# The usual path as the branch's first body, a flag made earlier in its slot, nested last tiles and a drain in each GpSimd tile

## The diff under test

The test of the branch is turned round: the usual path is the first body, and the recomputation is in Else. The tiles' loop and the last tiles are no longer common code; each of the two bodies has its own copy. The last tiles are nested, so that the first one that isn't used goes to its own drain, from which the engine leaves all levels. GpSimd's scatter of tile j-1 moves from the end of tile j-1 to the start of tile j, followed by `pool.drain()`; the very last scatter is in GpSimd's drain(n), with a semaphore of its own, for which SyncE waits behind the branch. The matmul over the violations moves to the end of slot 110 on TensorE, and the comparison that makes the flag moves ahead of slot 111's leak on VectorE.

```diff
-        def last_tiles(eng, n, body, drain):
-            for j in range(NT, MT):
-                with eng.If(n > j):
-                    body(j)
-                if drain:
-                    with eng.Else():
-                        if j == NT:
-                            drain(j)
-                        else:
-                            with eng.If(n > j - 1):
-                                drain(j)
-            if drain:
-                with eng.If(n > MT - 1):
-                    drain(MT)
+        def last_tiles(eng, n, body, drain, j=NT):
+            if j == MT:
+                return drain(j)
+            with eng.If(n > j):
+                body(j)
+                last_tiles(eng, n, body, drain, j + 1)
+            with eng.Else():
+                drain(j)
...
@@ SyncE (the other engines' branches are changed in the same way)
+            def all_tiles():
+                n_used = used_tiles(sp)
+                tiles(sp, step)
+                last_tiles(sp, n_used, lambda j: step(j, j % 2, j // 2), drain)
...
-            with sp.If(f_ > 0):
+            with sp.If(f_ < 1):
+                mlp(0, SECOND, NM + LAG)
+                all_tiles()
+            with sp.Else():
                 store_x2(NG - 2, NG - 2)
...
-            with sp.Else():
-                mlp(0, SECOND, NM + LAG)
...
-                    sp.wait_ge(s_out[i], 16 * ((n + 1 - i) // 2))
+                    sp.wait_ge(s_out[i], 16 * ((n - i) // 2))
...
+                all_tiles()
+            sp.wait_ge(s_last, 16)
...
@@ GpSimd
+            def scatter_out(j, s_, done_):
+                pool.wait_ge(s_si, j + 1)
+                pool.wait_ge(s_o2e, j + 1)
+                pool.sem_inc(s_hold, 1)
+                pool.indirect_dma_start(out, bass.IndirectOffsetOnAxis(ap=si[:, s_, 0:1].bitcast(U32), axis=0),
+                                        os[:, s_, :], None, bounds_check=TOK - 1, oob_is_err=False
+                                        ).then_inc(done_, 16)
+
             def tile(j, s_, half):
+                if not whole(j) or j > 0:
+                    scatter_out(j - 1, 1 - s_, s_out[1 - s_])
+                    pool.drain()
                 if not whole(j) or j > 1:
                     pool.wait_ge(s_out[s_], 16 * half)
...
-                pool.wait_ge(s_si, j + 1)
-                pool.wait_ge(s_o2e, j + 1)
-                pool.sem_inc(s_hold, 1)
-                pool.indirect_dma_start(out, ...
...
             def drain(n):
                 for i in range(2):
                     pool.wait_ge(s_xg[i], 16 * ((min(n + 3, MT) + 1 - i) // 2))
+                scatter_out(n - 1, (n - 1) % 2, s_last)
...
@@ TensorE
-                        if n == SECOND - 1:
-                            pe.wait_ge(s_vs, 1)
...
                         out_part(n - LAG)
+                    if not first and n == SECOND - 2:
+                        pe.wait_ge(s_vs, 1)
+                        pe.wait_ge(s_yhi, NC)
+                        pe.wait_ge(s_ylo, NC)
+                        pe.matmul(bank[STEADY[2]][:, 0:1], ones[:], violsum[:], start=True, stop=True
+                                  ).then_inc(s_vt, 1)
...
@@ VectorE
+                    if not first and n == SECOND - 1:
+                        dve.wait_ge(s_vt, 1)
+                        dve.tensor_scalar(flag[:], bank[STEADY[2]][:, 0:1], 0.0, None, ALU.is_gt).then_inc(s_flag, 1)
                     if G < NG:
                         leak(n)
...
-                        if n == SECOND - 1:
-                            dve.wait_ge(s_vt, 1)
-                            dve.tensor_scalar(flag[:], bank[STEADY[2]][:, 0:1], 0.0, None, ALU.is_gt).then_inc(s_flag, 1)
```

More of the change, by code:

```diff
@@ L331, in build @@
         s_out = [sem(f"s_out{i}") for i in range(2)]
+        s_last = sem("s_last")
         m2.close()
@@ L580, in _, with drain, step @@
                     store_x2(n // FT - 1, n // FT - 1)
+            def drain(n):
+                for p_ in range(4):
+                    sp.wait_ge(s_est[p_], 16 * (min(n, MT - 1) - K1 + 1))
+                for i in range(2):
+                    sp.wait_ge(s_out[i], 16 * ((n - i) // 2))
+                    sp.wait_ge(s_idr[i], 16 * ((min(n + 3, MT) - K1 + i) // 2))
+            def step(j, s_, half):
+                if not whole(j) or j + 1 < MT:
+                    weights(j + 1)
+                if not whole(j) or j + 3 < MT:
+                    load_ids(j + 3, 1 - s_)
+            def all_tiles():
+                n_used = used_tiles(sp)
+                tiles(sp, step)
+                last_tiles(sp, n_used, lambda j: step(j, j % 2, j // 2), drain)
             sp.wait_ge(s_zero, 16)
@@ L750, in tile @@
                     fetch(j + 3, 1 - s_, half + 1 + s_)
-                pool.wait_ge(s_si, j + 1)
-                pool.wait_ge(s_o2e, j + 1)
-                pool.sem_inc(s_hold, 1)
-                pool.indirect_dma_start(out, bass.IndirectOffsetOnAxis(ap=si[:, s_, 0:1].bitcast(U32), axis=0),
-                                        os[:, s_, :], None, bounds_check=TOK - 1, oob_is_err=False
-                                        ).then_inc(s_out[s_], 16)
             def mlp(first, lo, hi):
@@ L791, in _, with drain, all_tiles @@
             mlp(0, 0, SECOND)
+            def drain(n):
+                for i in range(2):
+                    pool.wait_ge(s_xg[i], 16 * ((min(n + 3, MT) + 1 - i) // 2))
+                scatter_out(n - 1, (n - 1) % 2, s_last)
+            def all_tiles():
+                n_used = used_tiles(pool)
+                tiles(pool, tile)
+                last_tiles(pool, n_used, lambda j: tile(j, j % 2, j // 2), drain)
             pool.wait_ge(s_flag, 1)
             f_ = pool.value_load(flag[0:1, 0:1], min_val=0, max_val=1)
-            with pool.If(f_ > 0):
+            with pool.If(f_ < 1):
+                mlp(0, SECOND, NM + LAG)
+                start_moe(0, NM + LAG)
+                all_tiles()
+            with pool.Else():
                 for i in range(GT):
@@ L1099, in _, with all_tiles @@
             mlp(0, 0, SECOND)
+            def all_tiles():
+                n_used = used_tiles(pe)
+                tiles(pe, tile)
+                last_tiles(pe, n_used, lambda j: tile(j, j % 2, j // 2), lambda n: result(n - 1, (n - 1) % 2))
             pe.wait_ge(s_flag, 1)
             f_ = pe.value_load(flag[0:1, 0:1], min_val=0, max_val=1)
-            with pe.If(f_ > 0):
+            with pe.If(f_ < 1):
+                mlp(0, SECOND, NM + LAG)
+                start_moe(0, NM + LAG)
+                all_tiles()
+            with pe.Else():
                 for n in range(SECOND, SECOND + LAG):
@@ L1408, in _, with all_tiles @@
             mlp(0, 0, SECOND)
+            def all_tiles():
+                n_used = used_tiles(act)
+                tiles(act, tile)
+                last_tiles(act, n_used, lambda j: tile(j, j % 2, j // 2), lambda n: scaled(n - 1, (n - 1) % 2, (n - 1) // 2))
             act.wait_ge(s_flag, 1)
             f_ = act.value_load(flag[0:1, 0:1], min_val=0, max_val=1)
-            with act.If(f_ > 0):
+            with act.If(f_ < 1):
+                mlp(0, SECOND, NM + LAG)
+                start_moe(0)
+                all_tiles()
+            with act.Else():
                 feature_hi(SECOND - 1)
@@ L1809, in _, with all_tiles @@
             mlp(0, 0, SECOND)
+            def all_tiles():
+                n_used = used_tiles(dve)
+                tiles(dve, tile)
+                last_tiles(dve, n_used, lambda j: tile(j, j % 2, j // 2), lambda n: None)
             dve.wait_ge(s_flag, 1)
@@ L1814, in _ @@
             at_branch = done[0]
-            with dve.If(f_ > 0):
+            with dve.If(f_ < 1):
+                mlp(0, SECOND, NM + LAG)
+                start_moe(0)
+                all_tiles()
+            with dve.Else():
+                done[0] = at_branch
                 feature_lo(SECOND - 1)
```

## The program it belongs to

```python
for t in range(S):                                    # B, H, S, D = 4, 8, 768, 48
    cur = np.einsum('bhd,bhe->bhde', u[None] * kt, vt)
    y[:, :, t] = np.einsum('bhd,bhde->bhe', rt, state + cur)
    state = wt[:, :, :, None] * state + np.einsum('bhd,bhe->bhde', kt, vt)
...
h = x @ w_in                                          # 384 -> 2048
x = np.maximum(0.01 * h, h) @ w_out
...
logits = xn @ en.T / tau                              # rows normalised
expert_idx = np.argmax(logits, axis=1)
gate_w = probs[np.arange(N), expert_idx]
for e in range(E):                                    # E = 8, inner width 1024
    mask = expert_idx == e
    h = np.maximum(x[mask] @ w1[e], 0.0)
    out[mask] = gate_w[mask, None] * (h @ w2[e])
```

## Where the time went without the edit

| what | value |
|---|---|
| time, median of 3 runs | 895.65 us (894.97 to 896.1) |
| profiled execution | 900.64 us, of which the span is 898.8 us |
| PE busy | 833.6 us (93%) |
| DVE, ACT, POOL busy | 543.5, 437.8, 196.3 us |
| chain that ended last | PE 74%, DVE 5%, issue 4%, ACTq 4%, DMA 3%, ACT 2% |
| scatters of results (L754) | 28, 28.7 us busy, 1026 ns each |

### Its profile

The page is one execution under the profiler, slowest core; times in us unless marked ns, Lnnn a source line. Parts: engine busy times, 40 slices in busy tenths (PEclk is TensorE's granted clock), DMA queues, the critical chain, the costliest instruction groups (busy, mean ns, idle before and its releaser), DMA issues.

```text
span 898.8 us, 17734 instructions
## 1 busy us (share of the span) xinstructions
PE 833.6 (93%) x5655; PEld 782.3 (87%) x5655; DVE 543.5 (60%) x1272; ACT 437.8 (49%) x918; POOL 196.3 (22%) x285
## 2 busy tenths in 40 slices
PE   4689999999959999999999998999799999999994
PEld 3578989999959999999999987999689989988884
DVE  4457768768846868878878763563452331545471
ACT  4445545455426446436436434555363443555571
POOL 5321101112111111211211100222333332333242
PEclk9789999999989999999999998999989999999998
DMA  8299122132162122122120000401551511476371
GB/s 169 60 202 224 37 64 47 36 71 38 40 76 62 37 49 63 36 49 63 37 49 29 1 14 31 159 18 37 167 184 46 175 42 48 169 247 204 128 267 33
DMA packets 141577, 78.84 MB, mean 88 GB/s; under 512 B 111566, under 2 KB 129525, under 8 KB 141362
## 3 DMA queue, kind: packets, MB, share of 16 engines
q1 hardware_dynamic: 134642, 64.55, 27.8%
q0 software_dynamic: 4544, 10.85, 3.8%
q10 hardware_dynamic: 2304, 2.36, 1.5%
HBM read 112.90 MB, written 11.63 MB: 139 GB/s over the span
## 4 chain that ended last, share of the span: by engine, by line
PE 74%; DVE 5%; issue 4%; ACTq 4%; DMA 3%; ACT 2%; SPq 1%; POOL 0%; DVEq 0%; POOLq 0%
PE bank L943 19%; PE bank L922 18%; PE bank L1027 11%; PE bank L996 11%; ACTq L1171 4%; PE bank L856 2%; PE bank L881 2%; PE bank L826 2%; PE bank L1008 2%; PE bank L876 2%; PE bank L861 1%; PE bank L977 1%; PE bank L888 1%; DMA idr<-token_lists 1%; DVE Xi L1460 1%
## 5 line engine op out<-in xcount | busy, mean ns | idle before, releaser
L922 PE MATMUL bank<-xhl,WRh 128*128 128x384 f32 x768 | 221.7, 343 | 22.3 <-DMA xhl<-xhl 17.1
L922 PEld LDWEIGHTS bank<-xhl,WRh 128*128 128x128 f32 x768 | 143.8, 191 | 23.3 <-issue 15.1
L1249 ACT COPY gw<-bank 128x384 f32<-128x384 f32 x128 | 61.5, 480 | 173.3 <-PE bank L922 173.0
L943 PE MATMUL bank<-WRh,gh 128*128 128x384 f32 x384 | 137.6, 358 | 0.0
L922 PE MATMUL bank<-xhl,WRl 128*128 128x384 f32 x384 | 131.7, 343 | 0.0
L943 PE MATMUL bank<-WRh,gl 128*128 128x384 f32 x384 | 130.3, 339 | 0.0
L943 PE MATMUL bank<-WRl,gh 128*128 128x384 f32 x384 | 130.3, 339 | 0.0
L1530 DVE TENSOR_TENSOR gl<-gw,gh 128x384 fp32r<-128x384 f32 x128 | 76.4, 597 | 70.0 <-ACT gh L1255 63.5
L1523 DVE SCALAR_TENSOR_TENSOR gw<-gw 128x384 f32<-128x384 f32 x128 | 71.2, 556 | 72.7 <-ACT gw L1249 72.7
L1255 ACT CAST gh<-gw 128x384 fp32r<-128x384 f32 x128 | 65.4, 511 | 96.2 <-DVE gw L1523 57.4
L1692 DVE TENSOR_TENSOR hl<-bank,hh 128x512 fp32r<-128x512 f32 x56 | 36.1, 687 | 85.2 <-ACT hh L1290 84.6
(11 more groups left out here) (187 smaller groups left out, 1624.9 us busy)
## 6 DMA issues: line engine op xcount, KB each, us to landing
stage<-in_moe_w_dram SPq DMA_DIRECT2D x96, 768.0 KB
Wn<-in_w_dram SPq DMA_DIRECT2D x24, 192.0 KB, 2.6
Rn<-in_r_dram SPq DMA_DIRECT2D x24, 192.0 KB, 3.4
Kn<-in_k_dram SPq DMA_DIRECT2D x24, 192.0 KB, 3.6
Vn<-in_v_dram SPq DMA_DIRECT2D x24, 192.0 KB, 2.6
x_moe<-x2s SPq DMA_DIRECT2D x24, 192.0 KB, 3.1
wraw<-in_moe_w_out_dram SPq DMA_DIRECT2D x4, 768.0 KB, 7.6
eraw<-in_moe_w_dram SPq DMA_DIRECT2D x4, 768.0 KB, 9.6
```

The lines of the kernel that those rows point to most:

```text
L922: mm = pe.matmul(bank[F_BANK[n % 2]][:, 0:GN], win(t_)[:, f // 4, k_, cols], xhl[G % 2][:, a, k_, :], start=(k_ == 0 and n_ == 0), stop=(k ...
L943: mm = pe.matmul(bank[O_BANK[i]][:, 0:DM], a[:, z, cols], wout(t_)[:, f, :], start=(f == 0 and n_ == 0), stop=(f == FT - 1 and n_ == 2))
L1249: act.copy(gw[:, n % 2, :], bank[F_BANK[n % 2]][:, 0:GN]).then_inc(s_g0, 1)
```

## Measured

Change in run time: -0.78%.

The changed kernel takes 888.56 us (median of 8 runs, 886.62 to 892.16) against 895.4 us (8 runs, 894.89 to 896.92) for the kernel before. The ratio is 0.9922, with a 95% interval of 0.9907 to 0.9938: 6.8 us less. In a later comparison the same two gave 0.9889 (0.9866 to 0.9913), 887.13 against 896.97 us.

What follows compares the result with a forecast made beforehand. The prediction took TensorE to bound the kernel, 833.6 of 898.8 us. From 895.65 us it took 4 us at the branch and 2 us at the tail, giving 889.6 us, range 885.5 to 894.

Steps and rivals of the forecast that it cites:

- 4 us at the branch: Sum forecast around the flag and slot 112: 0.5 us earlier flag, 2.5 us far jump, 1 us slow matmuls.
- The far jump: Between flag and slot 112: engines fall through to the usual path instead of jumping; 2.5 us off the 4.47.
- the earlier flag: Before slot 112: with the flag ahead of slot 111's leak, it comes 0.47 us sooner, counted as 0.5.
- The slow matmuls: Slot 112's first matmuls: a shorter pause may shorten about a dozen, 0.15 us extra each; some 2 us, 1 counted.
- The tail: Behind the last matmul, to the span's end: 3 us off and 1 us back, so 2 us won.
- SyncE's walk: Program's end: SyncE walks the unused tiles before waiting for the last scatter, instead of afterwards; 3 us off.
- 1 us back: Program's end: last scatter must follow the last gather's wait, plus a new jump past the unusual body; 1 us lost.
- The drain in each tile: GpSimd behind each scatter: a drain of a microsecond or two delays GpSimd but costs nothing on TensorE's path.
- The strongest case against: Tiles: drain waits 3 us or more for the scatter, each tile loses 0.4 us, 899 us; slower overall had chance 0.07.

## Looking back

### Why the prediction was right, and what it had wrong

The prediction was 889.6 us, from 4 us at the branch and 2 us at the end; the time was 888.56, ratio 0.9922 (0.9907 to 0.9938). The main cause of the gain is the branch, 5.8 of the 9.1 us found in the traces: the usual path used to lie behind the whole recomputation, and every engine paid for the jump. With the two bodies put back in the old order, everything else as changed, the ratio rose to 0.9956, TensorE stood 4.83 us in front of slot 112, the first behind the branch, instead of 1.38, and the granted clock of the 8 us behind fell from 1.00 to 0.63. The second cause, 3.3 us in the traces, is at the program's end, between the last os (ScalarE's copy of the last tile's result) and the span's end. There the prediction had the direction right for a wrong reason. Both terms were too small, and the number came out within 1.1 us partly by luck: the traces' terms give 8.7 us, the two comparisons 6.8 and 9.8.

- **The far jump, taken as 2.5 us off 4.47, and 0.5 us for the earlier flag.** From the end of the flag to slot 112's first matmul it went from 4.49 to 1.17 us: the jump was worth 3.3 us, 0.8 more than it was taken for. The earlier flag was worth its 0.5: with the flag made late again alone, the same 1.17 us passed behind it and TensorE stood 1.87 us instead of 1.38. Together the idle time of TensorE went from 5.18 to 1.38 us. The Trainium skill, "Runtime: NRT & Kernel Launch", section "Instruction fetch mechanics", says of a taken jump out of the two pages at hand that it "forces a DMA fetch of the target page before execution can continue". The trace agrees as far as a pause goes: TensorE stood 4.83 and 4.55 us where this kernel, in two forms, jumped over the recomputation; the fetch itself is in no view here.
- **The slow matmuls, counted as 1 us of 2.** All 2.0 us came: from slot 112's first matmul to slot 113's it was 5.25 us and is 3.25. Behind pauses of 5.18, 4.83, 1.90 and 1.87 us, in four kernels, the matmuls went at the lower of the clock's levels for a while; behind 1.38 us they didn't. It takes both cures. With the late flag and no far jump 1.5 of the 2.0 us were still lost in the trace (4.78 us from slot 112 to 113), so the half microsecond of the flag was worth 2 us in the traces. Whether the time shows it is open: the kernel with the late flag took 889.53 us, ratio 0.9923, with an interval of 0.9894 to 0.9952.
- **What the prediction didn't see: falling through alone wins nothing.** It credited the order of the bodies. With only the bodies swapped in the kernel before, the ratio was 1.003: the body then ended with a far jump to the common loop, and TensorE stood 4.55 us at tile 5, where the kernel before doesn't stand. It won 3.7 us at the branch and lost 5.5 us between slot 113 and the last os. That the jump makes the pause is concluded from where it appears and vanishes in these kernels; no row names it. With common tiles put back into the changed kernel it stood 3.80 us there and took 0.9949 (0.9929 to 0.9970) where the changed kernel beside it took 0.9889 (0.9866 to 0.9913). The copy of the loops in each body is what keeps the gain: the jump now comes at the program's end.
- **The tail, taken as 3 us off for SyncE's walk and 1 us back.** From the end of the last os it went from 10.34 to 7.00 us: 3.3, not 2. But SyncE's walk didn't hold the end before; it was there at 893.9 us of 898.8. The step that failed was to read the 8.4 us behind the last scatter as landing and SyncE's walk, without the rows of the program's end. GpSimd's final drain held it, 6.86 us long from 891.7 us, and next to it came TensorE's walk over the unused tiles, through at 895.1. Nesting alone in the kernel before gave 1.0006, the drain in each tile alone 0.9994. Taken out of the changed kernel alone, either loses: 0.9946 (0.9926 to 0.9965) without the drains, with a final drain of 6.94 us, and 0.9948 (0.9924 to 0.9972) with the last tiles tested one after the other again, TensorE at the end 12.7 us behind its last matmul. Both intervals are clear of the changed kernel's later ratio, 0.9889 (0.9866 to 0.9913), and overlap its first, 0.9922 (0.9907 to 0.9938), so it is the rows of the end that show the cause, and the times only agree with it.
- **The drain in each tile, judged to cost nothing on the path.** Almost so: GpSimd stood idle 71.8 us in 27 waits in front of the tiles' first copy, 1.98 us in the median and up to 5.39, and the way from slot 113 to the last os grew by 0.4 us, less than the same kernel and its variants differ among themselves there (340.0 to 341.5 us). It does cost at the very end, where it puts off the gather of tile 30, a tile that isn't used, for which the last scatter now waits: 4.15 us behind os, 0.88 before. The prediction named that wait and gave it part of 1 us. With the gathers of unused tiles left out, the scatter began 1.04 us behind os, and the kernel took 883.63 us where the changed one took 887.13. The strongest case against, every tile losing 0.4 us to the drain, didn't come.

The terms add up: 5.8 us at the branch and 3.3 at the end, less 0.4 between, are 8.7 us of trace, 0.9903 of 895.4 us, which lies between the two measured ratios, 0.9922 and 0.9889. Why these two differ, no run shows.

### What to carry to other kernels

Read the rows of the line where all engines leave together before explaining a tail: the one that drains last names the cause, and it may be an engine whose last instruction is long over. Put the usual path first in a branch and let it run to the program's end without meeting common code again; a far jump that is only moved cost 5.5 us at its new place, for 3.7 won at the old. Where TensorE stands between busy stretches, look at the clock behind the pause too: half a microsecond less of pause kept 1.5 us of slow matmuls away here, by the traces. Where two engines are late for different reasons, either cure alone may measure as nothing, as here (0.9994 and 1.0006); and work for tiles that nobody uses is worth a test on the count, here 3.5 us (887.13 to 883.63 us, with intervals that just overlap, and an end that was 2.3 and 3.1 us shorter than in the two traces of the changed kernel).

### What the runs showed of the hardware that wasn't expected

A drain of GpSimd behind indirect DMAs can take 7 us, and an earlier drain takes this off a later one. With no drain in the tiles the one at the program's end took 6.86, 6.94, 6.86 and 7.38 us in four kernels that had issued 28 scatters each. With drains in all tiles it took 0.06 to 0.30 us in most traces (2.13 and 2.43 us in two, both with another order of the code), with four of them in the last tiles 0.31 and 0.26; there the first of the four held GpSimd for 7.22 and 7.03 us behind 24 scatters. So it doesn't grow with the number of scatters between 24 and 28. A drain behind a scatter in each tile held GpSimd for 1.98 us in the median and for 1.6 to 5.4 in single tiles, which is 71.8 us in 27 tiles and far more than 7: it isn't a fixed sum of work that is only shared out. What the drain waits for, no run here shows.

A pause decides over the time behind it. Of TensorE's pauses in front of slot 112, those of 4.83 to 5.74 us were followed by the lower clock at once, those of 1.87 and 1.90 us by the lower clock after the first few matmuls, and those of 1.37 and 1.38 us, in eight traces, by none.

Jumping over skipped bodies is not cheap: with six unused tiles TensorE reached the program's end 12.7 us behind its last matmul in the flat form of the changed kernel (one test after the other), 7.2 us in the kernel before and 0.1 us in the nested form. That the length of the skipped body sets the price is likely, since TensorE, whose tile has the most instructions, was the last of the engines to get through, but it wasn't tried. Why the flat form took 5.5 us longer in the one than in the other wasn't tried either; each is one trace.
